# Three of the five query tiles of batch one's head pairs go ahead of the first MLP block, the other two beside it

### What does this kernel compute?

```python
cum = np.cumsum(np.maximum(s, 0.0), axis=-1)
bias = -(cum[:, :, :, None] - cum[:, :, None, :])
scores = np.where(causal, -1000000000.0, scale * q @ k.T + np.minimum(bias, 0.0))
attn = softmax(scores);  x = attn @ v                  # tokens x 512
x = x / sqrt(mean(x * x) + 1e-06) * rms_g
for w_gate, w_val, w_out in (first MLP, second MLP):
    g = x @ w_gate
    x = (g * sigmoid(g) * (x @ w_val)) @ w_out
```

### Which lines change?

Attention is now a list of jobs. Batch one's four pairs first run as FRONT jobs (tiles 2, 1, 0, keys 0 to 383), which give the 384 tokens of MLP block 0. Then the same pairs run as BACK jobs (tiles 4 and 3), beside the norm and MLP block 0, and then the other 12 pairs as WHOLE jobs. A BACK job loads and transposes k again, and splits v again. The times V of WHOLE and FRONT jobs stay in two token ranges; BACK has one with both heads. Raw q and k of FRONT jobs 1 to 3 have places of their own in a buffer that the MLP uses later, all four loaded at the start; the following jobs up to the end of batch two alternate between two places.

```diff
+    FRONT, BACK, WHOLE = (2, 1, 0), (FULL, 3), (FULL, 3, 2, 1, 0)
+    FRONT_KEYS = len(FRONT) * P
+    jobs = [(p, FRONT) for p in range(BATCH_PAIRS)] + [(p, BACK) for p in range(BATCH_PAIRS)]
+    jobs += [(p, WHOLE) for p in range(BATCH_PAIRS, PAIRS)]
+    JOBS = len(jobs)
+    units = [(g, i) for g, (p, tiles) in enumerate(jobs) for i in tiles]
...
+    PV_PARTS = {FRONT: (((0, 256, 128, 0), (1, 256, 128, 128)), ((0, 0, 256, 0), (1, 0, 256, 256))),
+                BACK: (((0, 384, 192, 0), (1, 384, 192, 192)),),
+                WHOLE: (((0, 256, 320, 0),), ((1, 256, 320, 0),), ((0, 0, 256, 0), (1, 0, 256, 256)))}
+
+    PV_AFTER = {FRONT: (2, 0), BACK: (3,), WHOLE: (2, 2, 0)}
+
+    Q_PIECES = {FRONT: ((("q", t, t * P) for t in range(3)), (("k", t, t * P) for t in range(3))),
+                BACK: ((("k", t, t * P) for t in range(4)), (("q", 4, 0), ("k", 4, TAIL), ("q", 3, P))),
+                WHOLE: ((("q", t, t * P) for t in range(4)), (("k", t, t * P) for t in range(4)), (("q", 4, 0), ("k", 4, TAIL)))}
+    Q_PIECES = {x: [list(y) for y in z] for x, z in Q_PIECES.items()}
+
+    Q_BESIDE = {3: (0, 1, 1), 2: (0, 1, 1), 5: (1, 2, 3)}
...
+    def attention_order(lo, hi):
+
+        g0, g1 = units[lo][0], units[hi - 1][0] + 1
+        for u in range(len(Q_PIECES[kind_of(g0)])):
+            yield "Q", g0, u, 0
+        yield "V", g0, 0, 0
+        yield ("M",) + units[lo] + (0,)
+        yield ("S",) + units[lo] + (0,)
+        for n in range(lo, hi + LAG + 2):
+            if n + 1 < hi:
+                yield ("M",) + units[n + 1] + (0,)
+            done = units[n - LAG - 1] if lo <= n - LAG - 1 < hi else None
+            pv = [x for x, i in enumerate(PV_AFTER[kind_of(done[0])]) if i == done[1]] if done else []
+            if done and kind_of(done[0]) == BACK:
+
+                for x in pv:
+                    yield "PV", done[0], x, 0
+                pv = []
+                if done[1] == BACK[-1] and done[0] + 1 < g1:
+                    yield "V", done[0] + 1, 0, 0
+            if lo <= n - LAG < hi:
+                yield ("T",) + units[n - LAG] + (0,)
+            if lo <= n - 1 < hi:
+                yield ("N",) + units[n - 1] + (0,)
+            if n < hi:
+                g, i = units[n]
+                k = kind_of(g).index(i)
+                if g + 1 < g1:
+                    for u in range(len(Q_PIECES[kind_of(g + 1)])):
+                        if Q_BESIDE[len(kind_of(g))][u] == k:
+                            yield "Q", g + 1, u, 0
+            if lo <= n - LAG < hi:
+                yield ("T",) + units[n - LAG] + (1,)
+            if n < hi:
+                yield ("E",) + units[n] + (0,)
+            if n + 1 < hi:
+                yield ("S",) + units[n + 1] + (0,)
+            for x in pv:
+                yield "PV", done[0], x, 0
+            if pv and done[1] == kind_of(done[0])[-1] and done[0] + 1 < g1:
+                yield "V", done[0] + 1, 0, 0
+            if lo <= n - LAG - 2 < hi:
+                before = units[n - LAG - 2]
+                if before[1] == kind_of(before[0])[-1]:
+                    yield "SQ", before[0], 0, 0
...
-    att = list(attention_order())
-    first = att.index(("SQ", BATCH_PAIRS - 1, 0, 0)) + 1
-    order, rest = att[:first], att[first:]
-
-    order.insert(30, ("LW", 0, 0, 0))
-    order.insert(len(order) - 16, ("W0", 0, 0, 0))
+    RING = ("T", "Q", "PV")
+    front = first_unit[BATCH_PAIRS]
+    order, rest = list(attention_order(0, front)), list(attention_order(front, UNITS))
+    order.insert(24, ("LW", 0, 0, 0))
+
+    cut = max(n for n, x in enumerate(order) if x[0] == "E") + 1
+    order, tail = order[:cut], order[cut:]
+    later = rest.pop(rest.index(("V", BATCH_PAIRS, 0, 0)))
+    for x in tail:
+        order.append(x)
+        order += rest[:HEAD_TAIL]
+        rest = rest[HEAD_TAIL:]
+    order += [later, ("W0", 0, 0, 0)]
     for x in prep_order(0):
-        order += rest[:2]
-        rest = rest[2:]
+        order += rest[:HEAD_PREP]
+        rest = rest[HEAD_PREP:]
         order.append(x)
 
-    done_by = {0: 2 * BATCH_PAIRS, 1: 4 * BATCH_PAIRS}
+    done_by = {0: 3 * BATCH_PAIRS, 1: JOBS}
...
+    SIDE = [g for g in range(BATCH_PAIRS, 3 * BATCH_PAIRS) if g % 2]
+    MAIN = [g for g in range(BATCH_PAIRS, JOBS) if g not in SIDE]
+    qk_place = [g if g < BATCH_PAIRS else BATCH_PAIRS + (g in SIDE) for g in range(JOBS)]
+    qk_need = [64 if g < BATCH_PAIRS else 128 * ((SIDE if g in SIDE else MAIN).index(g) + 1) for g in range(JOBS)]
+    qk_next = dict([(0, BATCH_PAIRS)] + list(zip(MAIN, MAIN[1:])) + list(zip(SIDE, SIDE[1:])))
...
+        def qk_tiles(g, name, t0, t1):
+            x = "qk".index(name)
+            if 0 < g < BATCH_PAIRS:
+                c0 = 3 * S + ((g - 1) * 2 + x) * FRONT_KEYS
+                got = u_flat[:, c0 + t0 * P:c0 + t1 * P]
+            elif g not in SIDE:
+                return (q_raw, k_raw)[x][:, t0:t1, :, :]
+            elif t0 == FULL:
+                got = x_t[:, 2, 2 * S + x * P:2 * S + (x + 1) * P]
+            else:
+                got = x_t[:, x, 2 * S + t0 * P:2 * S + t1 * P]
+            return got.rearrange("p (t h d) -> p t h d", h=2, d=D)
...
+            elif bank >= accs(before) and m == 0:
+                eng.wait_ge(u_done, q0[ph])
...
+                if kind == "Q" and b == len(Q_PIECES[kind_of(a)]) - 1 and a + 1 < JOBS:
                     if a == 0:
                         load_cum(1)
+                        load_qk(sp, SIDE[0])
+                        load_tail(BATCH_PAIRS)
+                    if a in qk_next:
+                        sp.wait_ge(ring_ready, ring_use[kind, a, b, c] + 1)
+                        load_qk(sp, qk_next[a])
+                    if a == 0:
...
             load_qk(act, 0)
+            for g in range(1, BATCH_PAIRS):
+                load_qk(act, g)
...
-                    if b == 1 and c == 0 and a:
-                        pe.wait_ge(ring_ready, ring_use["PV0", a - 1, 0, 0] + 1)
-                    if b == FULL and c == 0 and a:
-                        pe.wait_ge(ring_ready, ring_use["PV1", a - 1, 1, 0] + 1)
+                    if c == 0 and a:
+
+                        read = [ring_use["PV", a - 1, x, 0] for x in range(len(PV_PARTS[kind_of(a - 1)]))]
+                        pe.wait_ge(ring_ready, max(x for x in read if x < n) + 1)
```

More of the change, by code:

```diff
@@ L1 @@
+import itertools
 from contextlib import ExitStack
@@ L47, in attention_moe_program @@
     LAST_F = 2
+    HEAD_TAIL, HEAD_PREP = 1, 2
     XCOLS = 3 * S
@@ L56, in width @@
         return P * (i + 1)
[L59 to L98, removed]
@@ new lines, in attention_moe_program @@
+    FRONT, BACK, WHOLE = (2, 1, 0), (FULL, 3), (FULL, 3, 2, 1, 0)
[4 more added lines that the diff above has]
+    units = [(g, i) for g, (p, tiles) in enumerate(jobs) for i in tiles]
+    UNITS = len(units)
+    unit_of = {x: n for n, x in enumerate(units)}
+    first_unit = [unit_of[g, tiles[0]] for g, (p, tiles) in enumerate(jobs)] + [UNITS]
@@ new lines, in attention_moe_program, with kind_of @@
+    assert FRONT_KEYS == W
+    def kind_of(g):
+        return jobs[g][1]
+    PV_PARTS = {FRONT: (((0, 256, 128, 0), (1, 256, 128, 128)), ((0, 0, 256, 0), (1, 0, 256, 256))),
[5 more added lines that the diff above has]
+                WHOLE: ((("q", t, t * P) for t in range(4)), (("k", t, t * P) for t in range(4)), (("q", 4, 0), ("k", 4, TAIL)))}
@@ L104, in att_cost @@
             return 830 if i == FULL else (330, 360, 520, 680)[i]
-        return {"Q": 436, "PV0": 916, "PV1": 860}.get(kind, 10)
+        if kind == "PV":
+            return {FRONT: (700, 916), BACK: (2200,), WHOLE: (1350, 1350, 916)}[kind_of(p)][i]
+        return 110 * len(Q_PIECES[kind_of(p)][i]) if kind == "Q" else 10
     phases = [(t, m) for t in range(len(BLOCK_HALVES)) for m in range(MLPS)]
@@ L219, in attention_moe_program @@
     for n in range(UNITS):
-        now = S_RINGS[n % 2] if place[("S",) + tile_of(n) + (0,)] < EARLY else S_RINGS[0]
+        now = S_RINGS[n % 2] if place[("S",) + units[n] + (0,)] < EARLY else S_RINGS[0]
         s_banks.append(now)
@@ L243, in attention_moe_program, with summed, jobs_until @@
     for n in range(UNITS):
-        normed.append(normed[-1] + (1 if tile_of(n)[1] == FULL else 2))
+        normed.append(normed[-1] + (1 if units[n][1] == FULL else 2))
+    def summed(x):
+        return list(itertools.accumulate(x))
+    SIDE = [g for g in range(BATCH_PAIRS, 3 * BATCH_PAIRS) if g % 2]
[3 more added lines that the diff above has]
+    qk_next = dict([(0, BATCH_PAIRS)] + list(zip(MAIN, MAIN[1:])) + list(zip(SIDE, SIDE[1:])))
+    v_need = summed(32 if tiles == FRONT else 64 for p, tiles in jobs)
+    tail_need = summed(32 * (FULL in tiles) for p, tiles in jobs)
+    sq_need = summed(p % BATCH_PAIRS != 0 for p, tiles in jobs)
+    def jobs_until(tok):
+        return next(g + 1 for g in reversed(range(JOBS)) if jobs[g][0] // BATCH_PAIRS == tok // S
```

(116 more changed lines are left out.)

60 lines of the change are left out of this document (26 added, 34 removed).

### What does the profiler show before the change?

The page is one execution under the profiler, slowest core; times in us unless marked ns, Lnnn a source line. Parts: engine busy times, 40 slices in busy tenths (PEclk is TensorE's granted clock), DMA queues, the critical chain, the costliest instruction groups (busy, mean ns, idle before and its releaser), DMA issues.

```text
span 1179.4 us, 18475 instructions
## 1 busy us (share of the span) xinstructions
PE 1117.9 (95%) x6468; PEld 1036.1 (88%) x6468; DVE 590.8 (50%) x1260; ACT 529.7 (45%) x1105; POOL 540.5 (46%) x534
## 2 busy tenths in 40 slices
PE   5867999998899999997899999999999999999998
PEld 4656999997789889985799999999789999999986
DVE  6887557647666876666322433224632243322332
ACT  5765555555566666664322333223442233322323
POOL 3664667657567776674332332233223243232321
PEclk9986999999999999999999999999999999999999
DMA  7532554444444544422312221222131221112211
GB/s 178 148 91 77 137 147 139 115 126 120 137 129 128 158 120 120 116 73 72 99 54 72 72 64 45 71 60 84 54 107 56 70 85 59 52 56 72 72 36 54
DMA packets 184059, 109.88 MB, mean 93 GB/s; under 512 B 64865, under 2 KB 163169, under 8 KB 183969
## 3 DMA queue, kind: packets, MB, share of 16 engines
q1 hardware_dynamic: 181536, 108.12, 32.1%
q10 hardware_dynamic: 2432, 0.59, 0.2%
HBM read 103.88 MB, written 4.79 MB: 92 GB/s over the span
## 4 chain that ended last, share of the span: by engine, by line
PE 52%; DVE 2%; issue 1%; ACT 1%; DMA 0%; POOL 0%; SPq 0%; ACTq 0%; POOLq 0%
PE psum L1074 34%; PE psum L965 17%; DVE u_sp L735 1%; DMA out<-out_sb 0%; DVE xs L807 0%; ACT wo_sp L852 0%; PE psum L1057 0%; PE psum L1042 0%; DVE sq_sum L792 0%; DVE x_t L802 0%; ACT u_sp L859 0%; ACT out_sb L951 0%; POOL probs L684 0%; POOL wo_sp L650 0%; PE psum L1022 0%
## 5 line engine op out<-in xcount | busy, mean ns | idle before, releaser
L1074 PE MATMUL psum<-xs,gv_sp 128*128 128x384 f32 x3456 | 636.8, 340 | 0.0
L1074 PEld LDWEIGHTS psum<-xs,gv_sp 128*128 128x128 f32 x3456 | 592.6, 188 | 8.2 <-issue 4.6
L643 POOL TENSOR_TENSOR gv_sp<-raw,gv_sp 128x1024 fp32r<-128x1024 f32 x96 | 230.2, 2398 | 359.4 <-ACT gv_sp L845 358.4
L650 POOL TENSOR_TENSOR wo_sp<-raw,wo_sp 128x512 fp32r<-128x512 f32 x96 | 130.4, 1360 | 168.1 <-ACT wo_sp L852 168.1
L735 DVE TENSOR_TENSOR u_sp<-u_raw,u_sp 128x384 fp32r<-128x384 f32 (+1 forms) x96 | 131.9, 1375 | 120.3 <-ACT u_sp L859 119.9
L936 ACT ACTIVATE th<-psum 128x384 f32<-128x384 f32 x144 | 70.7, 491 | 237.9 <-PE psum L1074 237.3
L814 DVE SCALAR_TENSOR_TENSOR th<-th,psum 128x384 f32<-128x384 f32 x144 | 79.3, 551 | 187.9 <-ACT th L936 187.6
L965 PE MATMUL psum<-wo_sp,u_sp 128*128 128x512 f32 x648 | 158.3, 402 | 14.0 <-DVE u_sp L735 12.9
L965 PEld LDWEIGHTS psum<-wo_sp,u_sp 128*128 128x128 f32 x648 | 121.7, 190 | 47.6 <-DVE u_sp L735 17.4
L965 PE MATMUL psum<-u_sp,wo_sp 128*128 128x384 f32 x864 | 159.0, 340 | 1.1 <-POOL wo_sp L650 0.8
L965 PEld LDWEIGHTS psum<-u_sp,wo_sp 128*128 128x128 f32 x864 | 148.2, 188 | 3.5 <-issue 2.6
(11 more groups left out here) (73 smaller groups left out, 777.0 us busy)
## 6 DMA issues: line engine op xcount, KB each, us to landing
raw<-in_moe_w_gate SPq DMA_DIRECT2D x96, 256.0 KB, 3.0
raw<-in_moe_w_val SPq DMA_DIRECT2D x96, 256.0 KB, 3.4
raw<-in_moe_w_out SPq DMA_DIRECT2D x96, 256.0 KB, 2.9
cum_bc<-cum_scratch SPq DMA_DIRECT2D x32, 288.0 KB, 4.5
cum_tail<-cum_scratch SPq DMA_DIRECT2D x32, 144.0 KB, 3.8
v_raw<-in_v SPq DMA_DIRECT2D x32, 128.0 KB, 2.4
q_raw<-in_q SPq DMA_DIRECT2D x30, 128.0 KB, 2.5
k_raw<-in_k SPq DMA_DIRECT2D x30, 128.0 KB, 2.5
```

Of the source, the lines that this page charges most:

```text
L643: nc.gpsimd.tensor_tensor(gv_sp[n % GV_RING][:, LO, :, :, :].rearrange(flat), raw_tiles("gv", n), gv_sp[n % GV_RING][:, HI, :, :, :].rearr ...
L650: nc.gpsimd.tensor_tensor(wo_sp[n % WO_RING][:, LO, :], raw_tiles("wo", n), wo_sp[n % WO_RING][:, HI, :].bitcast(FP32), ALU.subtract).then ...
L1074: mm = nc.tensor.matmul(psum[:, bank, 0:W], w_sp[:, w, int(g), kt, :], x_sp[:, x, kt, c * W:(c + 1) * W], start=kt == 0 and (w, x) == PASS ...
```

### What were the times without the change?

| | before |
|---|---|
| time, median of 3 | 1180.55 us (1179.82 to 1181.09) |
| profiled execution | 1181.2 us, span 1179.4 us, mean granted clock 0.987 |
| PE busy | 1117.9 us (95%) |
| DVE, ACT, POOL busy | 590.8, 529.7, 540.5 us |
| mean DMA rate over the span | 93 GB/s |

### What did the forecast say?

Elementwise work was taken to bound the kernel from 40 to 68 us, PE from 112 us. The first MLP matmul 37 us earlier, less 30.5 us owed to PE, gains 6.5 us: 1174 us, range 1162 to 1184 us.

### What happened to the run time?

The edit cost 0.81% of the run time.

| | before | after |
|---|---|---|
| time, median | 1180.82 us (1179.82 to 1182.55, 4 runs) | 1190.84 us (1188.67 to 1192.01, 4 runs) |
| profiled execution, span | 1181.2 us, 1179.4 us | 1188.67 us, 1186.8 us |

The kernel became slower: the ratio is 1.0081, with a 95% interval of 1.0062 to 1.0100. I had forecast 1174 us, faster.

What follows compares the result with a forecast made beforehand.

Steps and rivals of the forecast that it cites:

- PE is the wall beside the MLP: From 112 us on, after the first MLP matmul, PE bounds the kernel; attention there costs only its PE time.
- what is owed to PE: Beside the MLP: 27.5 us of moved attention plus about 3 us for the split, 30.5 us in all.
- about two BACK jobs: During last squares, norm and first X, ahead of the first MLP matmul, about two BACK jobs would be done.
- the length I gave it: Last squares, norm and first X, up to the first MLP matmul, may take 27 us.
- 1.4: Pairs of attention formerly done between 68.60 and 111.95 us, now owed to PE beside the MLP.
- the price of the split: Beside the MLP, second transposes of k and smaller products with V cost about 3 us of PE.
- the four FRONT jobs: Ahead of the MLP: near 9 us each, 57% of a pair's time; four take about 35 us.
- the way to the other side: Head: first MLP matmul only 24 us earlier against 30.5 owed, about 1187 us; chance of slower 0.21.
- a lower granted clock: In the FRONT jobs, smaller units leave PE idle more often, so the clock drops early; no separate size given.
- v's split just in time: In the head, the next pair's split of V comes just before it is needed; no separate size given.
- four loads of q and k at the start: At the kernel's start, all four loads delay the first scores; no separate size given.

### Why was the prediction wrong?

**The main cause.** The change moved attention (the BACK jobs, that is tiles 4 and 3 of batch one's pairs, and work on later pairs) from ahead of the MLP to beside its first block, block 0. There it costs 37.7 us where the head gave back 30.8, and the median rose from 1180.82 to 1190.84 us. The first MLP matmul came at 81.19 us instead of 111.95, but the stretch from there to the start of block 1 grew from 201.3 to 239.0 us. From block 1 on both kernels take the same, 866.1 and 866.6 us. PE was already busy for 194.6 of those 201.3 us, so there was no room for what was moved there.

**Right: PE is the wall beside the MLP.** I had argued that attention costs only its PE time there. Of the 37.7 us, 34.5 are PE work; the 3.2 us of further idle time I had not counted.

**Wrong by 7.2 us: what is owed to PE.** I had put it at 30.5 us. The step that failed is that about two BACK jobs would be done between the end of the FRONT jobs and the first MLP matmul. That stretch, from the first scores of a BACK job on, had the length I gave it (27.4 us, I had said 27), but when it ended the BACK jobs had 5 of their 8 score units, 9 of their 52 transposed blocks of probabilities and none of their products with V. Transposes and products with V come three units and more behind the scores, and by then the MLP had begun. In block 0 of the kernel after, one BACK job takes 20.48 us from its scores to the next job's (timeline of PE):

```profile
97.64 1.03 PE L1100 MATMUL psum<-k_t,q_tail 128*128 128x288 f32 x6
...
116.83 1.31 PE L1158 MATMUL psum<-xs,gv_sp 128*128 128x384 f32 x6 [1.02 <-POOL gv_sp L733]
...
118.12 1.03 PE L1100 MATMUL psum<-k_t,q_tail 128*128 128x288 f32 x6
```

The 72 MLP matmuls in it at 0.176 us each, the spacing of a run of 18 in the kernel before, and 1.02 us of idle time leave 6.8 us for the job, an estimate. What was done ahead is about 7.5 us: 5 score units at 0.9, and 25 transposes of q and k and 9 of probabilities at 0.09 each, by the same stage's spacing. That is 1.1 jobs, not two, and the missing 0.9 are 6.1 us. With the 3.2 us of idle time that would be 9.3, so other terms were some 2 us too high. The counts of matmuls name one: block 0 got 258 more, of which 144 are the rest of the BACK jobs; the other 114 are 1.2 whole pairs of 93, where I had put 1.4.

**Not the step that failed: the price of the split.** I had said 3 us for k transposed twice and smaller products with V. By the spacing of the matmuls, worked out as above, a whole pair beside the MLP takes about 11.1 to 11.8 us and a pair split in FRONT and BACK about 12.9 to 13.8. With batch two's four pairs also split, and nothing else changed beside the MLP, block 0 took 245.9 us instead of 239.0, that is 1.7 us a pair. For batch one's four pairs that would be near 7 us, an estimate and over twice my 3, but a part of it falls into the head. Beside the MLP I had owed 11.5 and 3 us for two BACK jobs, 7.2 each, and one took 6.8; so there the price was not too low. The columns of the products with V are the same 6400 a pair, but they come in 40 matmuls instead of 28. Timeline of PE beside the MLP, a whole pair of the kernel before and a BACK job of the kernel after:

```profile
248.71 0.82 PE L1042 MATMUL psum<-pt_lo,v_sp 128*128 128x320 f32 x5
249.37 3.37 PE L1074 MATMUL psum<-xs,gv_sp 128*128 128x384 f32 x18
```

```profile
87.60 0.72 PE L1126 MATMUL psum<-pt_lo,v_sp 128*128 128x192 f32 x5
88.16 0.72 PE L1126 MATMUL psum<-pt_hi,v_sp 128*128 128x192 f32 x5
```

Start to start, five matmuls of 1216 columns in all take 0.66 us, and five of 832 columns 0.56 us: a third fewer columns save only a sixth of the time.

**Wrong by 6 us: the four FRONT jobs.** I had 35 us for them; it took 41.0 us from the first scores to the first of a BACK job. 5.3 of it is PE's wait for bias rows that were loaded behind the first weights. The failing step is that I scaled the time of a whole pair and left out the load queue: a job of three units lasts about 8 us where a pair lasted 16.9, so a load that waits for a buffer of two to come free has half as long to arrive. With the weights loaded later alone, that wait is gone, the FRONT jobs take 37.7 us and the kernel 1185.56 us (ratio 1.0033, 95% interval 1.0020 to 1.0045, against 1.0081), 5.3 less. It is still 0.33% slower than before, and block 0 is as long as it was, 238.9 us. So the wait made the loss greater, but with it gone the kernel still lost. One more thing in this part was not in my sum: the last FRONT job runs nearly out before BACK scores come, 8.5 us after its last scores (45.33 to 53.80), where a pair of the kernel before followed in 2.3 (66.28 to 68.60). PE is busy for 6.8 of those 8.5 us; what the hand-over costs was not tested.

The Trainium skill, in "DMA: Bandwidth & Descriptors", section "Issuing engines are not separate DMA queues", says that all loads share the same 16 engines and interleave, and that the time to issue one is usually small beside the load itself. The first half agrees with the trace: the bias rows landed in 4.6 us (median) with the weights loaded early, and in 3.2 us with the weights later. The second half agrees for one load: a load of weights took 0.5 to 0.9 us to issue and 4.2 to 5.0 (medians) to land. But six in a row held the queue from 22.24 to 25.87 us, and for the load behind them that is more than the 1.4 us lost in flight.

**Half right: the way to the other side.** The paragraph on how it could turn out slower had the first MLP matmul 24 us earlier against 30.5 owed; it was 30.8 against 37.7. It named a lower granted clock, and that came: 0.82 over the FRONT jobs where the kernel before had 1.00 up to 68 us. It named v's split just in time, which cost one wait of 1.2 us, and four loads of q and k at the start, which cost nothing (first scores at 12.77 us, before 12.55). The load that mattered was another one.

**What stays open.** How early the MLP could begin with no load in the way and the full clock. Two attempts to reorder the loads each put another wait in place of the first (5.9 us for v, 4.8 us for k). In the run with the wait for v, the last FRONT scores stood at 37.26 us, after a full clock up to there; with the weights later alone they stood at 41.30. By an estimate from these two, the MLP could begin 4.0 us earlier than the 78.11 us of the latter, and the kernel would end near 1181.5 us, level with the one before. No run shows such a kernel, and none came out faster than the one before.

### What carries over to other kernels?

When work is moved out of a stage with idle time into one where an engine is saturated, price it in that engine's time at the place it goes to, with what the split adds, and count as done ahead only the steps that are done by then: the first step of a unit says little of its last. Here that is 37.7 us owed against 30.8 us saved. When a unit of work gets shorter, look at every load whose buffer ring counts units: two buffers that gave 17 us of lead give 8, and what stands ahead in the same load queue (here 3.6 us of issuing weights) becomes a stop.

### What was not expected of the hardware?

The granted clock differed between runs over the same instructions. The list up to the last FRONT scores is the same in the run with the weights later and in the one that also has no BACK work ahead of the MLP. Busy time and granted clock of these, in that order:

```profile
12.88:43.00 30.12, 27.74 (x166) 21.72 (x167) 23.44 (x94) 21.90 (x72) 18.24 (x47) 0.83 0.61 153
```

```profile
12.76:43.00 30.24, 25.36 (x184) 19.23 (x184) 24.69 (x104) 23.86 (x80) 21.18 (x51) 0.96 0.65 162
```

At 0.83 PE looks busier and has done less, 166 matmuls against 184. In the first of the two the clock fell to its lower level (1.2 of 2.4 GHz) with no idle time of PE over 1.0 us in the 12 us ahead of it. From the scores of the last FRONT job's first tile to its last scores it took 6.9 us in the first (34.39 to 41.30, clock 0.50 from 33 on) and 4.0 in the second (33.03 to 37.06, clock 1.00). So two heads of this kernel can differ by some 3 us where the list is the same, and a difference of that size is not told by one profile; the length of block 0, at a clock of 0.99 to 1.00, agreed within 0.2 us in four runs.
